# Row softmax ahead of the last scatters, a shorter slot network and four wave stores

## The diff under test

The DRAM tensor of the logits is cleared at the start. Once the logits of the first six turns are scattered, they are read back, put through the row softmax with its division, and written to DRAM whole. The seventh turn's and the eighth turn's rows get their softmax in `l2_now`, in their own block, and are scattered after that; the tensor is then read back again, and TensorE transposes it with no further work on it. In the slot network the two groups of experts accumulate in one bank for each half of F, so that there are two Relus and 8 transposes in place of 16, and ScalarE copies the turned parts into a zeroed `h2T`. The output is laid out in waves of 4, 12, 12 and 6 token tiles; each wave is copied by both engines without a factor and leaves in one store. The tail blocks of `ytok` are zero-filled, so that the slot inputs use all 128 rows.

```diff
-QUADS_A = 5
-YW = D + 1
+OUT_WAVES = ((0, 1), (1, 4), (4, 7), (7, PER_QUAD))
+YW = D + 2
...
+        h2T_flat = x[:].rearrange("p t d -> p (t d)")[:, 0:2 * (FF + SPE)]
+        h2T = h2T_flat[:, 0:2 * FF].rearrange("p (g f q s) -> p g f q s", g=2, f=CHUNKS, q=4)
+        h2T_slots = h2T_flat.rearrange("p (g w) -> p g w", g=2)[:, :, 0:FF]\
+            .rearrange("p g (k s) -> p g k s", s=SLOTS)[:, :, :, 0:SPE]
...
+        OUT_BANKS = [(w, q, list(range(4 * a + q, min(4 * z, TILES), 4)))
+                     for w, (a, z) in enumerate(OUT_WAVES) for q in range(4)]
+        BY_SCALAR = [n for n, (_, q, _) in enumerate(OUT_BANKS) if q % 2]
...
+            sp.wait_ge(S["l2s_zeroed"], 1)
+            sp.dma_start(l2_rows, l2s[:, 0:TILES]).then_inc(S["l2_cleared"], 16)
...
+            sp.wait_ge(S["l2_scattered"], 16 * BLOCKS * (PHASES - 1))
+            sp.dma_start(l2t[:, 0:TILES], l2_rows).then_inc(S["l2_loaded"], 16)
+            sp.wait_ge(S["rows_ready"], 1)
+            sp.dma_start(l2_rows, l2t[:, 0:TILES]).then_inc(S["rows_stored"], 16)
+            sp.wait_ge(S["rows_stored"], 16)
             sp.wait_ge(S["l2_scattered"], 16 * TURN_TILES)
             sp.dma_start(l2t[:, 0:TILES], l2_rows).then_inc(S["l2_loaded"], 16)
-            for j, n in enumerate(BY_VECTOR):
-                w, q, tiles = OUT_BANKS[n]
-                sp.wait_ge(S["out_copied_v"], j + 1)
-                sp.dma_start(out_rows[:, tiles[0]:tiles[-1] + 1], o_sb[:, tiles[0]:tiles[-1] + 1])\
-                    .then_inc(S["stored"], 16)
-            sp.wait_ge(S["stored"], 16 * len(BY_VECTOR))
-            sp.wait_ge(S["stored_act"], 16 * len(BY_SCALAR))
+            for w, (a, z) in enumerate(OUT_WAVES):
+                first, end = 4 * a, min(4 * z, TILES)
+                sp.wait_ge(S["out_copied_v"], 2 * w + 2)
+                sp.wait_ge(S["out_copied_a"], 2 * w + 2)
+                sp.dma_start(out_rows[:, first:end], o_sb[:, first:end]).then_inc(S["stored"], 16)
+            sp.wait_ge(S["stored"], 16 * len(OUT_WAVES))
...
+            for n, (a, z) in enumerate(((TAIL, 2 * TAIL), (2 * TAIL, P))):
+                pool.wait_ge(S["l2s_zeroed"], 2 + n)
+                pool.memset(ytok[a:z, BLOCKS - 1:TURN_TILES:BLOCKS, 0:D], 0.0).then_inc(S["l2s_zeroed"], 1)
...
+                if turn < PHASES - 1:
+                    pool.wait_ge(S["l2_now_copied"], turn + 1)
+                else:
+                    pool.wait_ge(S["rows_stored"], 16)
+                    pool.wait_ge(S["now_ready"], turn - PHASES + 2)
...
+            pool.wait_ge(S["l2s_zeroed"], 4)
+            pool.memset(h2T_flat, 0.0).then_inc(S["h2t_zeroed"], 1)
...
-            products(PHASES, 0, 10)
+            products(PHASES, 0, 14)
             turn_maxima(0, 0)
-            products(PHASES, 10, 14)
+            products(PHASES, 14, 20)
             spread_maxima(0, 1)
-            products(PHASES, 14, len(PRODUCTS))
+            products(PHASES, 20, len(PRODUCTS))
...
+                    for g in range(2):
+                        for q in range(4):
+                            mm = pe.matmul(psum[32 * q:32 * q + 32, 4, 0:D], h2T[:, g, f, q, :],
+                                           u2_sb[:, 2 * q + g, f, :], start=(f, g) == (0, 0),
+                                           stop=(f, g) == (CHUNKS - 1, 1))
+                if end == CHUNKS:
+                    mm.then_inc(S["so_ready"], 1)
+            slot_up(0, 0)
+            slot_up(0, 1)
+            slot_up(1, 0)
+            turn_slots(0)
+            slot_up(1, 1)
+            slot_down(0, 2)
+            turn_slots(1)
+            slot_down(2, 4)
+            slot_down(4, CHUNKS)
+            pe.wait_ge(S["l2_loaded"], 32)
+            pe.wait_ge(S["l2t_padded"], 1)
             for n, quads in enumerate(QUAD_BANKS):
                 for j, g in enumerate(quads):
-                    if g in (0, QUADS_A):
-                        pe.wait_ge(S["rexp_ready"], 1 if g == 0 else 2)
-                    mm = pe.transpose(psum[:, 3 + n, j * P:(j + 1) * P],
-                                      c_quads[:, g].rearrange("p q s -> p (q s)"), ident[:])
+                    mm = pe.transpose(psum[:, (3, 5, 2)[n], j * P:(j + 1) * P],
+                                      l2_quads[:, g], ident[:])
                 mm.then_inc(S["c_turned"], 1)
             keep_warm(7, 3)
...
+                    if k == PHASES and f == 0:
+                        act.wait_ge(S["rows_shifted"], 1)
+                        act.activation(l2t[:, 0:TILES], l2t[:, 0:TILES], ACT.Exp).then_inc(S["rows_exp"], 1)
+                    if k == PHASES and f == 2:
+                        act.wait_ge(S["now_shifted"], 1)
+                        act.activation(l2_now, l2_now, ACT.Exp).then_inc(S["now_exp"], 1)
+                    if k == PHASES and f == 5:
                         act.wait_ge(S["shifted_ready"], 1)
...
+            act.wait_ge(S["now_shifted"], 2)
+            act.activation(l2_now, l2_now, ACT.Exp).then_inc(S["now_exp"], 1)
...
+            def relu_slots(half):
+                act.wait_ge(S["h2_ready"], half + 1)
+                act.activation(h2[:, half], psum[:, 2 + half, :], ACT.Relu).then_inc(S["relu2_ready"], 1)
+            def copy_slots(half):
+                act.wait_ge(S["h2t_ready"], half + 1)
+                turned = psum[:, 6 + half, :].rearrange("p (k s) -> p k s", s=SLOTS)
+                at_row = half * HALF_CHUNKS * 4
+                for g in range(2):
+                    ins = act.copy(h2T_slots[:, g, at_row:at_row + HALF_CHUNKS * 4],
+                                   turned[:, :, g * SPE:(g + 1) * SPE])
+                ins.then_inc(S["h2t_copied"], 1)
+            act.wait_ge(S["h2t_zeroed"], 1)
+            relu_slots(0)
+            copy_slots(0)
+            relu_slots(1)
+            copy_slots(1)
...
-                for i, t in enumerate(tiles):
-                    ins = act.activation(o_sb[:, t], psum[:, 4 * (w % 2) + q, i * P:(i + 1) * P], ACT.Copy,
-                                         scale=rr[:, t - PER_QUAD * q, q:q + 1])
-                ins.then_inc(S["out_copied_a"], 1)
-                act.wait_ge(S["out_copied_a"], j + 1)
-                act.dma_start(out_rows[:, tiles[0]:tiles[-1] + 1], o_sb[:, tiles[0]:tiles[-1] + 1])\
-                    .then_inc(S["stored_act"], 16)
+                act.copy(o_sb[:, tiles[0]:tiles[-1] + 1:4],
+                         psum[:, 4 * (w % 2) + q, 0:len(tiles) * P].rearrange("p (t d) -> p t d", d=P))\
+                    .then_inc(S["out_copied_a"], 1)
...
+            def shift_rows(t, size, largest):
+                step(dve.tensor_reduce(largest, t, AX.X, ALU.max))
+                return largest.unsqueeze(2).to_broadcast([P, size, SLOTS])
+            def divide_rows(t, size, total):
+                step(dve.tensor_scalar(total, total, 1e-9, None, ALU.add))
+                step(dve.reciprocal(total, total))
+                return dve.tensor_tensor(t, t, total.unsqueeze(2).to_broadcast([P, size, SLOTS]), ALU.mult)
...
+            rows = l2t[:, 0:TILES]
+            dve.wait_ge(S["l2_loaded"], 16)
+            largest = shift_rows(rows, TILES, rmax[:])
+            dve.tensor_tensor(rows, rows, largest, ALU.subtract).then_inc(S["rows_shifted"], 1)
+            dve.wait_ge(S["l2_now_copied"], PHASES)
+            largest = shift_rows(l2_now, BLOCKS, rmax_now[:, 0])
+            dve.tensor_tensor(l2_now, l2_now, largest, ALU.subtract).then_inc(S["now_shifted"], 1)
             dve.wait_ge(S["l2_kept"], PHASES)
-            maxima(0, 0, EARLY)
+            column_maxima(0, EARLY)
+            dve.wait_ge(S["rows_exp"], 1)
+            step(dve.tensor_reduce(rs[:], rows, AX.X, ALU.add))
+            divide_rows(rows, TILES, rs[:]).then_inc(S["rows_ready"], 1)
+            turned_maxima(0)
+            dve.wait_ge(S["now_exp"], 1)
+            step(dve.tensor_reduce(rs_now[:, 0], l2_now, AX.X, ALU.add))
+            divide_rows(l2_now, BLOCKS, rs_now[:, 0]).then_inc(S["now_ready"], 1)
+            shift_columns(0, 0, EARLY)
             dve.wait_ge(S["l2_kept"], EXPERTS)
-            maxima(1, EARLY, TURN_TILES)
+            column_maxima(EARLY, TURN_TILES)
+            dve.wait_ge(S["l2_sent"], EXPERTS)
+            largest = shift_rows(l2s[:, EARLY:TURN_TILES], BLOCKS, rmax_now[:, 1])
+            dve.tensor_tensor(l2_now, l2s[:, EARLY:TURN_TILES], largest, ALU.subtract).then_inc(S["now_shifted"], 1)
+            turned_maxima(1)
+            dve.wait_ge(S["now_exp"], 2)
+            step(dve.tensor_reduce(rs_now[:, 1], l2_now, AX.X, ALU.add))
+            divide_rows(l2_now, BLOCKS, rs_now[:, 1]).then_inc(S["now_ready"], 1)
+            shift_columns(1, EARLY, TURN_TILES)
...
-            dve.wait_ge(S["l2_loaded"], 16)
-            dve.wait_ge(S["l2t_padded"], 1)
-            quad_groups = ((0, QUADS_A), (QUADS_A, PER_QUAD))
-            for a, z in quad_groups:
```

(85 more changed lines are left out.)

6 lines of the change are left out of this document (2 added, 4 removed).

## The computation

```python
def _moe2_ref(x, phi, w1, w2):          # N, D = 4352, 128; 8 experts x 4 slots; F = 1024
    logits = x @ phi                    # 4352 x 32
    d = np.exp(logits - logits.max(0, keepdims=True))
    d /= d.sum(0, keepdims=True) + 1e-09
    slot_input = (d.T @ x).reshape(E, S_per_e, D)
    for e in range(E):
        h = np.maximum(slot_input[e] @ w1[e], 0.0)
        slot_out[e] = h @ w2[e]
    c = np.exp(logits - logits.max(1, keepdims=True))
    c /= c.sum(1, keepdims=True) + 1e-09
    return c @ slot_out.reshape(n_slots, D)
```

## The kernel as it stood

| what | us |
|---|---|
| time, median of 3 runs | 328.48 (327.11 to 328.57) |
| profiled execution, its own time | 328.89 |
| its span | 327.1 |
| PE, DVE, ACT, POOL busy | 277.1, 208.7, 92.0, 87.8 |
| last expert network begins (first Relu) | 278.09 |
| last scatter begins | 297.65 |
| logits read back, issued | 304.72 |
| first product of the slot network | 304.28 |
| first output product | 317.26 |

### Profiler output for the unedited kernel

One profiled execution on the slowest core, in us unless ns is written; L12 is line 12 of the kernel. 1 busy time (PEld: TensorE's weight loads), 2 busy tenths in 40 slices (PEclk: granted clock), 3 DMA queues, 4 the chain that ended last, 5 costly groups with the idle time before them and its releaser, 6 DMA issues.

```text
span 327.1 us, 6670 instructions
## 1 busy us (share of the span) xinstructions
PE 277.1 (85%) x2527; PEld 219.1 (67%) x2527; DVE 208.7 (64%) x863; ACT 92.0 (28%) x216; POOL 87.8 (27%) x108
## 2 busy tenths in 40 slices
PE   6999999962324459999989989989999999999991
PEld 3699989961212337877877777777678787765471
DVE  4625287997688867889778888888874100402344
ACT  2322034420000002242242242251342434342432
POOL 6000010000000420335434533632645470504100
PEclk9699999995555559999999999999999999999996
DMA  6999802222004013004013122121133300000207
GB/s 228 414 420 428 360 4 64 66 64 80 3 0 128 19 36 114 16 21 139 22 23 131 26 47 102 35 79 62 37 129 99 90 25 3 11 0 8 71 4 273
DMA packets 15039, 31.72 MB, mean 97 GB/s; under 512 B 2848, under 2 KB 8864, under 8 KB 13984
## 3 DMA queue, kind: packets, MB, share of 16 engines
q1 hardware_dynamic: 11872, 27.98, 23.8%
q0 software_dynamic: 2560, 2.79, 3.3%
q10 hardware_dynamic: 576, 0.52, 0.5%
HBM read 26.28 MB, written 5.01 MB: 96 GB/s over the span
## 4 chain that ended last, share of the span: by engine, by line
PE 60%; DVE 15%; POOL 8%; issue 6%; DMA 6%; ACT 2%; SPq 1%; DVEq 0%; POOLq 0%; ACTq 0%
PE psum L531 15%; PE psum L539 13%; POOL kq_sb L378 8%; PE psum L439 5%; PE psum L426 5%; DMA kq_sb<-x_by_token,tokens 4%; PE psum L558 4%; PE psum L622 3%; PE psum L410 3%; DVE feats L1148 2%; PE psum L703 2%; PE psum L568 2%; DMA kq_sb<-kT 2%; DVE feats L962 2%; DVE x L1061 1%
## 5 line engine op out<-in xcount | busy, mean ns | idle before, releaser
L378 POOL DMA_INDIRECT kq_sb<-x_by_token,tokens x40 | 41.3, 1032 | 109.9 <-DVE tokens L1127 94.4
L844 ACT ACTIVATE v_flat<-psum 128x544 f32<-128x544 f32 x64 | 39.8, 624 | 89.5 <-PE psum L531 89.5
L388 POOL DMA_INDIRECT slot_logits_by_token<-kq_sb,tokens x40 | 40.0, 1001 | 54.7 <-ACT kq_sb L866 44.6
L1148 DVE TENSOR_TENSOR feats<-digit_pad,steps 128x640 bf16<-128x640 int16 (+1 forms) x86 | 43.3, 537 | 0.3
L531 PE MATMUL psum<-kq_sb 128*128 128x272 f32 x128 | 39.3, 422 | 1.5 <-ACT kq_sb L837 0.9
L622 PE MATMUL psum<-mask_pad,feats 128*128 128x32 bf16 (+1 forms) x490 | 22.3, 179 | 20.9 <-DVE feats L1148 18.0
L539 PE MATMUL psum<-v_flat,kq_sb 128*128 128x272 f32 x128 | 38.4, 412 | 0.0
L531 PE MATMUL psum<-kq_sb,v_flat 128*128 128x272 f32 x128 | 37.6, 407 | 0.9 <-ACT kq_sb L887 0.7
L622 PEld LDWEIGHTS psum<-mask_pad,feats 128*128 128x128 bf16 x490 | 19.3, 99 | 27.9 <-DVE feats L1148 12.8
L539 PE MATMUL psum<-v_flat 128*128 128x272 f32 x128 | 37.6, 409 | 0.4 <-ACT v_flat L844 0.4
L962 DVE TENSOR_TENSOR feats<-ab 128x2048 f32<-128x2048 f32 (+1 forms) x10 | 19.6, 1963 | 10.6 <-PE psum L439 6.6
(11 more groups left out here) (236 smaller groups left out, 455.1 us busy)
## 6 DMA issues: line engine op xcount, KB each, us to landing
u_sb<-u SPq DMA_DIRECT2D x8, 1024.0 KB, 18.9
kq_sb<-wts SPq DMA_DIRECT2D x8, 512.0 KB
v_flat<-wts SPq DMA_DIRECT2D x8, 512.0 KB
kq_sb<-kT SPq DMA_DIRECT2D x4, 512.0 KB, 5.8
v_flat<-v SPq DMA_DIRECT2D x4, 512.0 KB, 6.5
kq_sb<-qT SPq DMA_DIRECT2D x4, 512.0 KB, 8.3
x_by_token<-x SPq DMA_DIRECT2D x4, 512.0 KB, 3.2
out<-x SPq DMA_DIRECT2D x6, 256.0 KB, 3.1
```

The source lines that it names most:

```text
L378: pool.indirect_dma_start(out=xg[0:rows, b, :], out_offset=None, in_=x_dram, in_offset=bass.IndirectOffsetOnAxis(ap=tokens[0:rows, which, ...
L388: pool.indirect_dma_start(out=l2_dram, out_offset=bass.IndirectOffsetOnAxis(ap=tokens[0:rows, which, b:b + 1], axis=0), in_=l2_now[0:rows, ...
L844: act.activation(hT[:, f % 2].rearrange("p (b t) -> p b t", b=2), psum[:, 2 + 2 * (f % 2):4 + 2 * (f % 2), 0:HALF], ACT.Relu)\
L1148: dve.tensor_tensor(above[:, a * P:z * P].rearrange("p (g j c) -> p g j c", j=shape[2], c=side), digit_pad[:, a * side:z * side].rearrange ...
```

## Timing with the edit

Run time went down by 1.4%.

| | before | after |
|---|---|---|
| median, us (4 runs each) | 328.52 (327.11 to 329.88) | 324.46 (323.80 to 325.56) |
| ratio after / before | | 0.9858, 95% interval 0.9820 to 0.9895 |
| profiled execution: own time, span | 328.89, 327.1 | 325.56, 323.8 |

The kernel got faster by 1.4%, some 4.7 us by the ratio and 4.1 by the medians. The forecast was 2.2 us.

The account below looks back on a forecast made before the run. The prediction took the last 50 us to be bound by waits almost wholly on TensorE, and the output by writing 2.2 MB. Gains 0.5 + 1.6 + 0.3 less 0.2 took 328.48 to 326.3 us, range 324.4 to 328.9.

Parts of the forecast that it names:

- The slot inputs: Between last expert network and slot network: TensorE's chain kept, 0.2 us lost to extra work between last logits and their exponential.
- The slot network: Stretch of 10.4 us near the end: filler and half the Relu go, transposes halved, together 1.6 us off.
- The output: Last stage, 9.8 us: bound by writing 2.2 MB, which unscaled copies and four stores cannot change; 0.3 us off.
- The exponential inside the last network: Moved from chunk 3 to chunk 5, ACT waits less than 2.21 us for the shifted columns: 0.5 us saved.
- The row softmax: At the end: leaves little on TensorE's chain; second read-back lands near 311.5, about a microsecond ahead of its use.
- The start: Early clears and memsets fall where GpSimd and the queues have room: priced at nothing.
- The stated way to a slower kernel: Six experts' rows run late, seventh scatter ends after 297, transposes wait for read-back: about 330.5 us; chance of slower 0.14.

## Looking back

### Why the prediction was too small

The forecast was 326.3 us, 2.2 below the kernel before; measured were 324.46, with the ratio saying 4.7 us below. The direction was right, and 324.46 lies at the very edge of the stated range of 324.4 to 328.9. The main cause of the miss is that TensorE's products of the slot inputs got faster, 2.8 us instead of 5.8 for the first 70 passes, by the zero-filled tail blocks (the last block of a turn, 32 rows of 128). No term of the forecast has this. The gain at the end of the kernel was 4.94 us by the two traces, 2.74 more than forecast; 1.60 of these 2.74 are the slot inputs, 0.78 the output, 0.16 the slot network, 0.14 the last network and 0.06 the rest. Taken term by term:

- **The slot inputs: the step that failed.** This is the stretch from the last expert network to the first product of the slot network. The forecast took TensorE's time in it as given, and took 0.2 us off the gain for the added row softmax of the last block. It passed over the zero-filled tail blocks. In the kernel before, the 70 passes of products over the first seven turns took 5.8 us, because a fifth of them had 32-row weights; in the changed kernel, all with 128 rows, 2.8 us. The chain then moved from TensorE to VectorE, to its column maxima and the last block's row softmax, so that 1.4 of those 3 us showed at the end: the stretch went from 10.56 to 9.16 us. With the 32-row tails put back alone it took 10.59 us; with only the full rows put into the kernel before it took 8.82, and the kernel as a whole 0.9946 of before. Instead of a loss of 0.2 us this stretch gave 1.40.
- **The slot network: right.** Dropping the filler between the halves of the second product, halving the Relu and dropping 8 of 16 transposes was put at 1.6 us; the three were not undone one by one. The stretch fell from 10.47 to 8.71, by 1.76, and with the old slot network put back alone it was 10.53 us. This is the largest single part of the gain.
- **The output: a term mis-sized.** It was argued that the stage is bound by writing 2.2 MB, and that four stores cannot change the bytes, so 0.3 us. The stage fell from 9.84 to 8.76, 1.08 us. The bytes stayed but the rate did not: the bulk moved at 403 GB/s against 378. With the stores cut to four tiles each, and nothing else, it moved at 379 and the stage took 9.22 us. The rest is partly luck: with the full tail rows alone put into the kernel before, the same output code as before took 9.31 us. In that trace ScalarE's issue of one store took 0.42 us instead of 0.88, and its next copies began 0.46 us earlier in the stage. Against that execution the change gives 0.55 us. And at 378 GB/s 2.23 MB take 5.9 us (an estimate from the rate), so writing alone never bound the whole stage. The Trainium skill says in "Perfetto Trace Analysis", DMA Optimizations, that larger transfers use memory bandwidth better, and that going from 2 KB to 4 or 8 KB can improve the rate dramatically. The traces agree in the direction, with 6% in the rate for 2 KB to 6 KB of a partition.
- **The exponential inside the last network: right.** ScalarE's wait for the shifted columns ahead of it was to get shorter, for 0.5 us. It fell from 2.21 to 1.30 us, and the network's stretch from 15.63 to 14.99, by 0.64. Before, one group of TensorE's products started 0.55 us late behind that exponential (1.46 us behind the group ahead of it instead of 0.91); after, none did. With the row softmax put back to its old place the stretch stayed at 14.98, so the row softmax has no part in it. The later place of the exponential and of the products around it was not undone alone.
- **The row softmax: right in what it cost, half right in what it bought.** It was said to leave little on the chain, and the read-back to land near 311.5, about 1 us ahead of its use; it did, 0.8 us ahead. The clock time itself is luck, since this execution was 1.64 us later than the one before when the last network began; the distance to the use is what counts. What was not said is that the early row softmax and the short slot network need one another. Put back behind the last scatter, it held the copy of the slot outputs until 314.44, while TensorE was done at 312.5, and cost 0.67 us from the first slot product to the first output product. Its price in front is 0.33 us of VectorE's chain, so 0.34 us are left of its gain ahead of the output.
- **The start: no term, and none shown.** The early memset and the clear were priced at nothing; the clear was not undone alone. The memset stretched one VectorE operation from 0.18 to 1.61 us, but moved to where VectorE is idle it gave no time (0.9853 of before against 0.9858), since the chain ran over a landing gather at that moment. The Trainium skill states in "SBUF — State Buffer", SBUF: two separate sides, that a GpSimd operation and a VectorE operation in a mode with two ports take a shared port pair exclusively, and that the one that comes second blocks. The trace agrees for this one operation, which ended 0.03 us after the memset; in which mode it ran, no run here shows.

The stated way to a slower kernel was that the softmax and store of the first six turns' rows run late and push both last scatters back, the seventh to an end after 297. It did not happen: the seventh scatter ran from 289.12 to 295.1, the eighth began at 300.92, behind its own softmax.

The sum was 0.5 + 1.6 + 0.3 - 0.2; the traces have 0.64 + 1.76 + 1.08 + 1.40, and 0.06 for the stretch from the copy of the slot outputs to the first output product.

### What to carry to other kernels

When small products are spread over column groups, look at every form in the group, not at the mean of the line: here a fifth of the passes with 32 rows took the overlap from their neighbours too, and filling the rows with zeros was cheaper than leaving them out. Where DMA writes are on the chain, ask for the rate as well as for the bytes: here pieces of 6 KB moved 6% faster than pieces of 2 KB. Before a stretch of one trace is taken as the price of an edit, look at it in other kernels with the same code: here it differed by 0.5 us. Before a speed-up of one chain is priced, look which chain stands right behind it: here VectorE's took half of TensorE's gain, and the late row softmax would have taken 0.67 us of the slot network's 1.76.

### What the runs showed of the hardware

- A pass of 129 columns with a 32-column weight tile is recorded with some 280 ns, and 80 of them on four column groups took 3.4 us when all tiles had 128 rows: one each 42 ns. With 16 of the 80 at 32 rows, the 80 took 6.5 us. The same at 130 columns: 24 passes in 0.87 us with full rows and 2.13 with short tails.
- A GpSimd memset of 2056 columns (1.82 us) beside a VectorE operation on 34 elements: the operation took 1.61 or 1.62 us in the five kernels where the two met, and 0.18 us in the three where they did not.
- The output's bulk moved at 403, 402, 403, 397 and 407 GB/s in the five kernels with each wave in one store and at 378, 377 and 379 in the three with pieces of at most 2 KB of a partition.
- In two of the profiled executions of kernels with wave stores (10.24 and 10.21 us for the output) a trickle of 12 to 36 GB/s followed the bulk, for some 1.5 and 0.8 us; in the three others it did not. What makes it was not found.
- In two executions of the same output code ScalarE's issue of one store took 0.88 and 0.42 us, its next copies began 2.76 and 2.30 us into the stage, and the stage took 9.84 and 9.31 us.
